# The first tile of each expert stage, started before its tables and run through alone, in a fused attention and two-stage mixture-of-experts kernel

## The edit

It has these parts:

- During the attention stage VectorE counts in `need` which chunks are needed until expert 0 has 128 rows. SyncE waits for the scatters of those chunks alone and loads the first tile of stage 1 before it writes the pads; it starts the raw weights of expert 1 only when three tiles have been loaded. Stage 2 does the same with a count of tiles, and holds the raw weights at the fourth piece of its expert 1.
- The first 128 rows of `sorted1` and `sorted2` are padded at the start of the kernel.
- Tile 0 goes through both products before TensorE waits for the tables. Tile 1 gets its first product ahead of the loop, which runs from 1 on TensorE.
- `tables` calls `between()`, in which VectorE handles the first tile's rows and splits the remaining weights.
- The flag that chooses the slow path is computed ahead of the last norms. The weight splits of expert 0 come two units earlier.
- The one-hot, `ones` and `before` matrices of the ranks are fp32r.

```diff
+            for dst in (sorted1, sorted2):
+                sp.dma_start(dst[0:P, :], padrow[:, :]).then_inc(first_pad, 16)
...
+            sp.wait_ge(need_ready[0], 1)
+            chunks = [sp.value_load(needi[0:1, q:q + 1], min_val=16, max_val=16 * NCHUNK // 2) for q in range(2)]
             sp.wait_ge(fl_ready, 1)
...
+            sp.wait_ge(first_pad, 32)
+            for q in range(2):
+                for b in range(B):
+                    sp.wait_ge(landed[q][b], chunks[q])
+            sp.dma_start(xin[:, :], sorted1[0:P, :]).then_inc(moes[0]["x_in"], 16)
             pads(0)
+            sp.wait_ge(moes[0]["x_in"], 48)
             for k in range(RAWS, 2 * E * RAWS):
-                if k == (E + 2) * RAWS:
+                if k == (E + 1) * RAWS + len(SOON):
+                    sp.wait_ge(need_ready[1], 1)
+                    end = sp.value_load(tab[0:1, 0, TAB_LAST:TAB_LAST + 1], min_val=E - 1, max_val=TILES - 2)
+                    tiles = sp.value_load(needi[0:1, 2:3], min_val=16, max_val=16 * TILES)
+                    sp.wait_ge(moes[0]["x_in"], 16 * end + 48)
+                    sp.wait_ge(moes[0]["sc"], tiles)
+                    sp.dma_start(xin[:, :], sorted2[0:P, :]).then_inc(moes[1]["x_in"], 16)
                     pads(1)
+                    sp.wait_ge(moes[1]["x_in"], 48)
                 sp.wait_ge(w_split, k - RAWS + 1)
                 load_raw(k)
...  (ScalarE)
+                act.sem_inc(mo["ext"], 1)
+                copy_xt(0)
+                for n in range(2):
+                    relu(0, n)
+                copy_ht(0)
                 if m == 0:
                     for q in range(2):
                         for b in range(B):
                             act.wait_ge(landed[q][b], 16 * NCHUNK // 2)
-                else:
-                    act.wait_ge(moes[0]["sc"], 16 * last + 32)
-                act.wait_ge(pad0_done[m], 16)
-                act.dma_start(xin[:, :], (sorted1, sorted2)[m][0:P, :]).then_inc(mo["x_in"], 16)
-                act.sem_inc(mo["ext"], 1)
                 act.wait_ge(tabs[m], 1)
...
-                act.wait_ge(pads_done[m], 16 * E - 16)
-                copy_xt(0)
-                load_rows(1)
-                for n in range(2):
-                    relu(0, n)
+                act.wait_ge(pad01_done[m], 32)
+                load_rows(1, ends[0:m])
...
                 copy_xt(1)
+                act.wait_ge(pads_done[m], 16 * E - 32)
                 load_rows(2)
                 with act.Fori(0, last) as p:
-                    copy_ht(p)
                     with_next_expert(act, m, p - 1, split_hi, LATE)
                     with_next_expert(act, m, p, split_hi, SOON)
...
                     load_rows(p + 3)
+                    copy_ht(p + 1)
...  (VectorE, place1)
+                if 0 < n < NCHUNK - 1:
+                    j = (n + 1) % 2
+                    if n > 1:
+                        v.wait_ge(needed, n - 1)
+                    v.scalar_tensor_tensor(out=need[0:1, j:j + 1], in0=RANKS[0:1, (B - 1) * E:(B - 1) * E + 1], scalar=float(P),
+                                           in1=need[0:1, j:j + 1], op0=ALU.is_lt, op1=ALU.add).then_inc(needed, 1)
...  (VectorE, in the middle of tables)
+                between()
...
+            def first_rows1():
+                keep_ext(0, 0)
+                rest_xt(0, 0)
+                for q in LATE:
+                    split_lo(0, 0, q)
...  (VectorE, place_row; then the end of stage 1)
+                step(5, v.scalar_tensor_tensor(out=need[0:1, 2:3], in0=bank[3][0:1, 32:33], scalar=float(P), in1=need[0:1, 2:3],
+                                               op0=ALU.is_lt, op1=ALU.add))
...
+                    def first_rows2():
+                        keep_ext(1, 0)
+                        rest_xt(1, 0)
+                        with_next_expert(v, 0, last, split_lo, LATE)
+
+                    tables(1, link, first_rows2)
...  (TensorE, ranks)
-                pe.matmul(bank[3][:, 32:32 + E], before[:, :], ohr, start=True, stop=False)
-                last = pe.matmul(bank[3][:, 32:32 + E], ones[:, :], acc, start=False, stop=True)
+                pe.matmul(bank[3][:, 32:32 + E], before_r[:, :], ohr, start=True, stop=False)
+                last = pe.matmul(bank[3][:, 32:32 + E], ones_r[:, :], acc, start=False, stop=True)
...  (TensorE, the stage)
                 transpose_x(0)
                 for n in range(2):
                     first_product(0, n, 0, E * RAWS * m)
+                transpose_h(0)
+                second_product_hi(0, 0, E * RAWS * m)
+                second_product_lo(0, 0)
                 pe.wait_ge(tabs[m], 1)
-                pe.wait_ge(mo["xT_lo"], 1)
                 transpose_x(1)
                 last = pe.value_load(tab[0:1, m, TAB_LAST:TAB_LAST + 1], min_val=E - 1, max_val=TILES - 2)
-                with pe.Fori(0, last) as p:
+                slot, pieces = weights(1)
+                first_product(1, 0, slot, pieces)
+                if m == 0:
+                    transpose_y(1)
+                    logits_y(1)
+                first_product(1, 1, slot, pieces)
+                transpose_x(2)
+                if m == 0:
+                    ranks_y(1)
+                with pe.Fori(1, last) as p:
```

More of the change, by code:

```diff
@@ L87, in build @@
         before = sb("before", [P, P])
+        ones_r = sb("ones_r", [P, P], F32R)
+        before_r = sb("before_r", [P, P], F32R)
         iota8 = sb("iota8", [P, E])
@@ L113, in build @@
         z4 = sb("z4", [P, 3, B, E])
-        oh5 = sb("oh5", [P, 2, B + 1, E])
+        oh5 = sb("oh5", [P, 2, B + 1, E], F32R)
+        placed = sb("placed", [P, E])
         accbase = sb("accbase", [P, E])
@@ L125, in build @@
         r8 = sb("r8", [P, 8, E])
+        oha = sb("oha", [P, 2, E], F32R)
         slot2 = sb("slot2", [P, 1], I32)
+        need = sb("need", [P, 3])
+        needi = sb("needi", [P, 3], I32)
         with ExitStack() as phase:
@@ L192, in build @@
         pads_done = [sem(f"pads_done{m}") for m in range(2)]
-        pad0_done = [sem(f"pad0_done{m}") for m in range(2)]
+        pad01_done = [sem(f"pad01_done{m}") for m in range(2)]
         q_ready, iq_ready, sf_ready, r_ready, k_ready = (sem(n) for n in ("q_ready", "iq_ready", "sf_ready", "r_ready", "k_ready"))
@@ L201, in build @@
         gp_chain, dve_chain, redo_chain = sem("gp_chain"), sem("dve_chain"), sem("redo_chain")
+        tab_chain, first_pad, redo_pad = sem("tab_chain"), sem("first_pad"), sem("redo_pad")
+        needed, need_ready = sem("needed"), [sem(f"need_ready{m}") for m in range(2)]
         fl_sum, fl_ps, fl_ready = sem("fl_sum"), sem("fl_ps"), sem("fl_ready")
@@ L335, in _ @@
                 sp.wait_ge(padaddr[0], 2)
+                row = sp.value_load(padi[0:1, 0, 0:1], min_val=0, max_val=N)
+                sp.dma_start(sorted1[bass.ds(row, P), :], padrow[:, :]).then_inc(redo_pad, 16)
+                sp.wait_ge(redo_pad, 16)
+                for b in range(B):
+                    sp.wait_ge(landed[1][b], 16 * (NCHUNK // 2 + NCHUNK))
             with sp.Else():
@@ L359, in _ @@
                                   pattern=[[1, P]], channel_multiplier=-1))
+            link(gp.tensor_copy(ones_r[:, :], ones[:, :]))
+            link(gp.tensor_copy(before_r[:, :], before[:, :]))
             link(gp.iota(iota8[:, :], [[1, E]], base=-E, channel_multiplier=0, allow_small_or_imprecise_dtypes=True))
@@ L390, in tokens @@
                 gp.wait_ge(rts[0]["slots"], n + 1)
+                if n == 0:
+                    gp.wait_ge(first_pad, 32)
                 gp.wait_ge(row_copied, min(B * n + B, UNITS))
@@ L552, in step @@
                     exps1(c - 1)
-                if u >= UNITS - RAWS:
-                    split_hi(0, 0, u - UNITS + RAWS)
+                if UNITS - RAWS - 2 <= u < UNITS - 2:
+                    split_hi(0, 0, u - UNITS + RAWS + 2)
             def first(u, b):
@@ L609, in exps, with load_rows @@
                 act.activation(r1[:, 6:7], r1[:, 4:5], ACT.Exp, scale=-1.0).then_inc(rts[1]["ex"], 1)
+            ends = []
             for m in range(2):
                 mo = moes[m]
-                def load_rows(g):
+                def load_rows(g, before=()):
                     off = act.value_load(tab[0:1, m, bass.ds(g + TAB_OFF, 1)], min_val=0, max_val=SLOTS - P)
                     act.wait_ge(mo["ext"], g + 1)
+                    for end in before:
+                        act.wait_ge(moes[0]["sc"], 16 * end + 32)
                     act.dma_start(xin[:, :], (sorted1, sorted2)[m][bass.ds(off, P), :]).then_inc(mo["x_in"], 16)
@@ L636, in _ @@
                             act.wait_ge(landed[q][b], 16 * NCHUNK // 2)
-                else:
-                    act.wait_ge(moes[0]["sc"], 16 * last + 32)
-                act.wait_ge(pad0_done[m], 16)
-                act.dma_start(xin[:, :], (sorted1, sorted2)[m][0:P, :]).then_inc(mo["x_in"], 16)
-                act.sem_inc(mo["ext"], 1)
```

(86 more changed lines are left out.)

47 lines of the change are left out of this document (21 added, 26 removed).

## The computation

```python
# attention with a decaying state: B, H, S, D = 4, 8, 768, 48
for t in range(S):
    cur = einsum('bhd,bhe->bhde', u * k[t], v[t])
    y[t] = einsum('bhd,bhde->bhe', r[t], state + cur)
    state = w[t][..., None] * state + einsum('bhd,bhe->bhde', k[t], v[t])
x = y as [N, DM] rows                      # N = 3072, DM = 384

# expert stage 1 (E = 8 experts, F = 1024), one expert per row
logits = normalized(x) @ normalized(emb).T / tau
e = argmax(logits);  gate = softmax(logits)[e]
x = gate * (relu(x @ w1[e]) @ w2[e])

# expert stage 2, with other weights
logits = x @ w_gate;  e = argmax(logits);  gate = softmax(logits)[e]
out = gate * sigmoid(x @ w_output_gate)[e] * (relu(x @ w1[e]) @ w2[e])
```

## Baseline

| what | before |
|---|---|
| median time | 836.56 us |
| profiled execution: time, span | 833.41 us, 831.7 us |
| TensorE busy | 740.6 us (89%) |
| VectorE busy | 504.0 us (61%) |
| ScalarE busy | 390.4 us (47%) |
| GpSimd busy | 155.7 us (19%) |
| share of TensorE in the chain that ended last | 70% |
| TensorE's wait for the first `xin` of stage 1 | 13.7 us |
| TensorE's wait for the first `xin` of stage 2 | 7.4 us |
| granted clock, 195 to 210 us | 0.50 |
| granted clock, 540 to 550 us | 0.50 |

### One profiled run, no edit

One profiled execution on the slowest core, in us unless ns is written; L12 is line 12 of the kernel. 1 busy time (PEld: TensorE's weight loads), 2 busy tenths in 40 slices (PEclk: granted clock), 3 DMA queues, 4 the chain that ended last, 5 costly groups with the idle time before them and its releaser, 6 DMA issues.

```text
span 831.7 us, 21488 instructions
## 1 busy us (share of the span) xinstructions
PE 740.6 (89%) x5583; PEld 653.1 (79%) x5584; DVE 504.0 (61%) x1357; ACT 390.4 (47%) x760; POOL 155.7 (19%) x197
## 2 busy tenths in 40 slices
PE   0689999982699999999999999569999999999994
PEld 0578777872588889898889888559999999999993
DVE  3989999986375574665575755535536263436621
ACT  1456676873254453544454544124525253425520
POOL 2344655554000000000000000100001100001100
PEclk9999999996799999999999999869999999999997
DMA  3366678744553342332343533125425151515110
GB/s 61 115 161 157 177 219 244 208 119 145 192 180 101 106 138 88 107 113 96 107 128 100 188 101 107 49 88 190 145 84 185 48 189 35 186 43 185 47 33 25
DMA packets 50269, 103.75 MB, mean 125 GB/s; under 512 B 7921, under 2 KB 29904, under 8 KB 50224
## 3 DMA queue, kind: packets, MB, share of 16 engines
q1 hardware_dynamic: 30080, 67.77, 26.0%
q10 hardware_dynamic: 15024, 21.17, 9.3%
q0 software_dynamic: 5120, 14.26, 4.8%
HBM read 85.73 MB, written 19.01 MB: 126 GB/s over the span
## 4 chain that ended last, share of the span: by engine, by line
PE 70%; DVE 10%; issue 7%; ACT 4%; ACTq 2%; DMA 2%; SPq 2%; POOL 1%; POOLq 0%; DVEq 0%
PE bank L1257 18%; PE bank L1283 17%; PE bank L1291 10%; PE bank L1262 9%; PE bank L1272 5%; PE bank L1246 2%; PE bank L1224 2%; DVE SF L728 2%; DVE Q L719 2%; ACT wall L532 2%; PE bank L1080 1%; PE bank L1143 1%; DVE Kb L733 1%; POOL rkp L378 1%; PE bank L1165 1%
## 5 line engine op out<-in xcount | busy, mean ns | idle before, releaser
L1257 PE MATMUL bank<-wall,xT_hi 128*128 (+1 forms) x660 | 180.6, 409 | 3.8 <-ACT xT_hi L621 3.8
L1283 PE MATMUL bank<-wall,hT_hi 128*128 x880 | 167.2, 341 | 0.7 <-ACT hT_hi L630 0.5
L1283 PEld LDWEIGHTS bank<-wall,hT_hi 128*128 128x128 f32 x880 | 154.5, 189 | 8.2 <-issue 5.8
L828 DVE TENSOR_TENSOR wall<-raw,wall 128x1024 f32 (+1 forms) x96 | 112.0, 1221 | 61.3 <-ACT wall L532 58.1
L1257 PEld LDWEIGHTS bank<-wall,xT_hi 128*128 128x128 f32 x660 | 120.2, 193 | 24.9 <-issue 3.5
L625 ACT ACTIVATE hs<-bank 128x512 f32<-128x512 f32 x110 | 65.0, 591 | 112.9 <-PE bank L1262 105.7
L532 ACT ACTIVATE wall<-raw 128x1024 f32 (+1 forms) x96 | 95.0, 1049 | 41.1 <-issue 41.1
L630 ACT ACTIVATE hT_hi<-bank 128x512 fp32r<-128x512 f32 x110 | 59.7, 595 | 77.9 <-PE bank L1272 77.9
L1262 PE MATMUL bank<-wall,xT_lo 128*128 (+1 forms) x330 | 95.6, 398 | 0.0
L1291 PE MATMUL bank<-wall,hT_lo 128*128 x440 | 91.1, 348 | 0.0
L447 POOL DMA_INDIRECT sorted<-yrow,slot x28 | 27.2, 972 | 308.3 <-DVE yrow L970 308.3
(11 more groups left out here) (192 smaller groups left out, 978.0 us busy)
## 6 DMA issues: line engine op xcount, KB each, us to landing
raw<-wall_in SPq DMA_DIRECT2D x96, 512.0 KB, 3.8
xin<-sorted ACTq DMA_DIRECT2D x59, 194.0 KB
rk<-rk_in SPq DMA_DIRECT2D x48, 192.0 KB
wb<-w_in SPq DMA_DIRECT2D x48, 96.0 KB
v_in<-v_src ACTq DMA_DIRECT2D x24, 192.0 KB
vT<-vT_in ACTq DMA_DIRECT2D x48, 96.0 KB
sorted<-padrow SPq DMA_DIRECT2D x16, 194.0 KB, 2.1
sorted<-yrow,slot POOLq DMA_INDIRECT x28, 2.6
```

The costliest lines, as they stand in the source:

```text
L828: v.tensor_tensor(w_lo[:, slot, cols], raw[:, q], w_hi[:, slot, cols].bitcast(F32), ALU.subtract).then_inc(w_split, 1)
L1257: pe.matmul(bank[n][:, :], xT_hi[:, k, :], w[:, bass.ds(slot, 1), cols].rearrange("p o n -> p (o n)"), start=(k == 0 and w is w_hi), stop= ...
L1283: pe.matmul(bank[2][:, 0:DM], hT_hi[:, j, :], w[:, bass.ds(slot, 1), W2 + j * DM:W2 + (j + 1) * DM].rearrange("p o n -> p (o n)"), start=( ...
```

## Timing with the edit

The kernel needs nearly the same time, 0.39% less.

The changed kernel took 833.35 us against 837.59 us before (medians of 20 runs each): ratio 0.9961, 95% interval 0.9946 to 0.9977. By that ratio it is faster by some 3.3 us, where 12 us were forecast. A difference of two such ratios carries some 2.5 to 3 us.

A forecast was written before the change was run, and what follows sets the result against it. TensorE was taken as the bound almost everywhere, with pauses ahead of each expert stage and per-tile work able to shrink. The terms 6 + 4 + 3 - 1 = 12 us gave 824.5 us, range 817 to 832 us.

The forecast's parts named there:

- the early start of the two stages: Heads of both expert stages: the first tile's rows need only early scatters or loads; 6 us and 4 us gained.
- The first stage, 6 us forecast: Start of stage 1: most of the 13.7 us returns as a new wait; logits near 224 us against 229.8 us.
- the end of tile 0: Stage 1: from near 196.5 us, 7.0 us first product, about 2 us relu to copy, 4.5 us second; near 212 us.
- The tables are ready before that: Stage 1: the tables are finished before tile 0, run through on its own, ends near 212 us.
- The release of the raw weights: Stage 1: expert 1's raw weights held until tile 2's rows are in, near 216 us; three pieces land in some 7 us.
- The second stage, 4 us forecast: Start of stage 2: load sent at 538.5 us, first product near 542.3 us instead of 548.1 us, less some 2 us of overlap.
- some 2 us of overlap back: Stage 2 head: running tile 0 alone gives back some 2 us of the earlier start.
- The pieces being loaded already: Stage 2 head: three raw pieces are already there, given as the reason that 4 us are gained.
- The ranks, 3 us forecast: Each tile's ranks: 0.34 us in four passes, about half goes in fp32r; some 3 us over 28 tiles.
- The attention stage, 1 us lost: Attention stage: extra VectorE and GpSimd instructions cost about 1 us.
- The strongest way to a slower kernel: Held raw weights starve following experts' splits, ScalarE's stall repeats for two or three tiles: about 841 us; slower given 0.05.

## Review

### Why the prediction was wrong

The forecast was 824.5 us, as a sum of 6 us in the first stage, 4 us in the second, 3 us from cheaper ranks, less 1 us. The measured gain is 3.3 us by the recorded ratio of 0.9961 (medians of 833.35 and 837.59 us). The step that failed is the early start of the two stages: 10 us were counted on it, and it gave some 2 us without the hold on the raw weights, and less than nothing with it.

**The main cause.** The gain is the fp32r ranks', and the rest of the change lost a part of it. The kernel before with fp32r ranks alone took 827.59 us against 836.03 us (0.9886), and the whole change without them took 837.43 us, 1.0037 of the kernel before. The largest loss is the hold, SyncE's wait for three loaded tiles before it sends expert 1's raw weights: with only that wait taken out of the changed kernel it took 828.03 us (0.991 instead of 0.9961, 4.3 us). With the hold out and the ranks in fp32, so that the early start and its order were left alone, the kernel took 833.92 us against 836.03 us (0.9972, 2.3 us).

**The first stage, 6 us forecast.** The way was forecast, the sizes not: holding expert 1's raw weights until three tiles are loaded was seen to put ScalarE's splits, and behind them the logits, on TensorE's path. But the logits were put at 224 us and came at 232.7 us, and the stretch from the last ranks of the attention stage to the end of the second tile grew from 48.4 to 52.1 us. Without the hold it took 45.8 us, so the early start gave 2.6 us there at best.

- The mis-sized term is the end of tile 0: forecast near 212 us, measured 220.8 us. The ranks ended at 199.6 us instead of 196.5 us. Then 3.0 us passed before the first transposes, with nothing in the profile to explain them. The second product waited 2.6 us for VectorE, and took 6.0 us instead of the 4.5 us forecast, since the clock was at 1.2 GHz from 216.1 to 219.5 us. "The tables are ready before that" failed: VectorE finished them at 213.2 us and its fills of `ybuf` and `yrow` at 214.6 us, because three splits of 1.2 us stand in the middle of the tables and 2.7 us without work ahead of them.
- The release of the raw weights hangs on that end: tile 2's rows are loaded after tile 1's are transposed, and these wait on TensorE for tile 0's second product. It was put at 216 us and came at 224.3 us. From the release to the logits the forecast had 8 us, and 8.4 us were measured; three pieces took 6.7 us to land, where some 7 us had been counted. So this part was right, and started 8 us late.
- The wait of 8.1 us that came of this brought the clock to 1.2 GHz from 229.7 to 239.9 us, in the middle of the next products. In the chain of waits the logits, the next nine matmuls and three transposes took 6.1 us, and the same work takes 3.3 us at 2.4 GHz, so the low clock cost some 3 us, an estimate. The sum has no term for a low clock behind this wait.

**The second stage, 4 us forecast.** The first product was expected at 542.3 us and started at 544.5 us, 3.6 us sooner than before. From the end of stage 1's last tile to the end of stage 2's second tile only 0.8 us came (43.8 to 43.0 us). The failed step is "some 2 us of overlap back": the stretch from the first product to the end of the second tile went from 26.6 to 31.0 us, 4.4 us. TensorE's waits in it grew from 0.3 us to 3.4 us: 1.4 us for a relu of tile 1, ahead of which ScalarE reads the tables and makes three splits, 1.0 us for the copy of tile 1's rows, 0.3 us for a relu of tile 0, and 0.7 us that the profile does not explain. The pieces being loaded already, as the forecast argued, did not help. With these splits moved ahead of the copy of tile 1's rows the kernel took 0.9987 of the kernel before, and a wait of 2.1 us for that copy had taken the place of the wait for the relu. ScalarE waited for no load ahead of these splits, so the hold of the second stage does not show there; it was not taken out by itself. The rest of the 4.4 us is open.

**The ranks, 3 us forecast.** The mechanism was right and the term was too small: 0.26 us per tile, 6.5 us over 25 tiles in the trace, and 6.3 us (in the changed kernel) to 9.5 us (in the kernel before) in timed runs. The term halved the 0.34 us that the chain shows for a tile's ranks; over 28 tiles that is 4.8 us and not 3 us, so part of the miss is in the multiplication. The chain also leaves out what overlaps: each of the two matmuls that went was worth 0.11 us or more of TensorE's pace.

**What the forecast lacked.** In the changed order the loop of stage 1 gives back part of the ranks' gain: 281.2 us against 278.5 us with fp32r ranks alone. With tile 0 interleaved as before (and the weights not held) it takes 278.1 us, so it belongs to that order of the engines: copying and splitting hT at the loop's end instead of its start. With fp32 ranks the changed order costs nothing there, 285.5 us against 285.0 us. Tiles with the second half of an expert's splits take 11.3 us in the changed kernel and 10.9 us with the order back. Which of the engines' moved instructions does it was not tried. As the heads get 1.9 and 2.3 us longer with the order back, the two kernels took about the same time, 828.82 and 828.03 us.

**The attention stage, 1 us lost.** No run settles this. Its last ranks start between 196.3 and 199.2 us in the profiled executions of two kernels that have the same code there.

**The strongest way to a slower kernel.** It was named as the hold starving the splits of several experts in turn, to 841 us. The hold's damage stayed in the first two tiles; after them the tiles of the changed kernel take 10.7 to 11.9 us, and without the hold 10.8 to 11.9 us but for 12.1 us in the last.

### What to carry to other kernels

An early start is worth only what the engine in the next place can use: counted from the last ranks, tile 0 ended 16 us sooner (21.3 us instead of 37.3 us), and tile 1 ended 3.7 us later, because ScalarE's splits, and the weights for them, stood behind it in series. Before a transfer is held back for the sake of another, follow what waits for it, and ask what its release hangs on: here tile 0 ended 8.8 us later than forecast, and the release came 8.3 us later. And price the small work that is done in every tile: two tiny matmuls less, 28 times over, gave 6.3 us, and both earlier starts together 2.3 us even without the hold.

### What the runs showed of the hardware

- A matmul of 8 columns costs TensorE 0.11 us of its pace at 2.4 GHz, from start to start, in fp32 and fp32r alike. In fp32 the profile has two of each (48 against 23 instructions of one line in 24 and 23 tiles).
- TensorE stood 3.0 us between the last ranks and tile 0's transposes, and VectorE 2.7 us (200.8 to 203.4 us) at the same place, with nothing in the profile to explain it. In other runs TensorE's pause there was 1.4 to 3.5 us. Both engines pass a branch for the slow path there; that the branch is the cause is not shown.
- The clock fell to 1.2 GHz in a wait of 8.1 us and stayed there into the next products, 10.2 us in all. Behind a wait of 2.6 us it was low for 3.4 us, and in the kernel without the hold, whose waits there were 2.7 us, for 3.4 us at a time. In another execution a wait of 2.3 us at the same place left it at 2.4 GHz.
- Of six 512 KB loads sent within 2.7 us, the landings that the traces tell were 6.6 and 7.4 us after the issue in one kernel and 4.9 and 7.6 us in another; loads sent 1.1 us apart landed after 3.6 us.
